# The weights of both MoEs laid out in DRAM by partition

### What does this kernel compute?

```python
# q, k, v: (4, 8, 768, 64); attention with 8 global and 96 local keys -> x: (3072, 512)
def moe(x, phi, w1, w2):        # soft: w1 (8, 512, 1024), w2 (8, 1024, 512), 32 slots
    logits = x @ phi
    d = softmax(logits, axis=0)
    slot_input = (d.T @ x).reshape(8, 4, 512)
    for e in range(8):
        slot_out[e] = np.maximum(slot_input[e] @ w1[e], 0.0) @ w2[e]
    return softmax(logits, axis=1) @ slot_out.reshape(32, 512)

def moe2(x, w_gate, w1, w2):    # top-1: each token goes to one of 8 experts, same weight shapes
    logits = x @ w_gate
    expert_idx, gate = argmax(logits, axis=1), softmax(logits)[expert_idx]
    for e in range(8):
        out[expert_idx == e] = gate * (np.maximum(x[expert_idx == e] @ w1[e], 0.0) @ w2[e])
```

### Which lines change?

The host puts each piece's rows in the order of the SBUF partition that they go to, so that a partition's 16 KB lie together in DRAM; the loads read them so. Before, a w2 piece took eight rows of 2 KB for each partition, and a w1 piece four rows of 4 KB. The slots, the queue, the order of the loads and what they wait for are the same, and so is what lands in SBUF. load_rows takes a half or a quarter of each partition's 16 KB (8 or 4 KB in a row).

```diff
--- before.py
+++ after.py
@@ -107,12 +107,7 @@
         def load_piece(sp, i, slot):
 
             second, g, k = PIECES[i]
-            if second:
-                w = w2_d[g * REP + k].rearrange("(c p) f -> p c f", p=P)
-            else:
-                w = w1_d[g * REP:(g + 1) * REP, k * P:(k + 1) * P, :].rearrange("e p f -> p e f")
-            sp.dma_start(slot.rearrange("p (c f) -> p c f", c=FC if second else REP), w
-                         ).then_inc(slot_loaded[i % NSLOT], 16)
+            sp.dma_start(slot, w2_d[g * REP + k] if second else w1_d[g * DC + k]).then_inc(slot_loaded[i % NSLOT], 16)
 
         c_stored = sem("c_stored")
         st_out = sem("st_out")
@@ -1447,18 +1442,18 @@
     def load_v2(sp, e, where, loaded):
 
         sp.dma_start(where.rearrange("p (c f) -> p c f", c=FC),
-                     v2_d[bass.ds(e, 1)].rearrange("a (c p) f -> p (a c) f", p=P)).then_inc(loaded, 16)
+                     v2_d[bass.ds(e, 1)].rearrange("a p (c f) -> p (a c) f", c=FC)).then_inc(loaded, 16)
 
     def load_v1(sp, e, later):
 
         sp.dma_start(first_weights(later).rearrange("p (c f) -> p c f", c=DC),
-                     v1_d[bass.ds(e, 1)].rearrange("a (c p) f -> p (a c) f", p=P)).then_inc(v1_loaded[later], 16)
+                     v1_d[bass.ds(e, 1)].rearrange("a p (c f) -> p (a c) f", c=DC)).then_inc(v1_loaded[later], 16)
 
     def load_rows(sp, e, chunks, loaded):
 
         n = chunks.stop - chunks.start
         sp.dma_start(w2l[:, 0, chunks.start * D:chunks.stop * D].bitcast(F32).rearrange("p (c f) -> p c f", c=n),
-                     v2_d[bass.ds(e, 1), chunks.start * P:chunks.stop * P].rearrange("a (c p) f -> p (a c) f", p=P)
+                     v2_d[bass.ds(e, 1), :, chunks.start * D:chunks.stop * D].rearrange("a p (c f) -> p (a c) f", c=n)
                      ).then_inc(loaded, 16)
 
     @block.sync
@@ -2156,6 +2151,13 @@
               "n": np.concatenate([words(inputs["n_global"]), words(inputs["n_local"])], axis=1)}
     for name in ("moe_phi", "moe_w1", "moe_w2", "moe2_w_gate", "moe2_w1", "moe2_w2"):
         arrays[name] = np.ascontiguousarray(inputs[name])
+    w1, w2 = arrays["moe_w1"], arrays["moe_w2"]
+    arrays["moe_w1"] = np.ascontiguousarray(w1.reshape(NE // REP, REP, DC, P, F).transpose(0, 2, 3, 1, 4)
+                                            ).reshape(NE // REP * DC, P, WSIZE)
+    arrays["moe_w2"] = np.ascontiguousarray(w2.reshape(NE, FC, P, D).transpose(0, 2, 1, 3)).reshape(NE, P, WSIZE)
+    for name, n in (("moe2_w1", DC), ("moe2_w2", FC)):
+        w = arrays[name]
+        arrays[name] = np.ascontiguousarray(w.reshape(NE, n, P, w.shape[2]).transpose(0, 2, 1, 3)).reshape(NE, P, WSIZE)
     nc = bacc.Bacc("TRN2", target_bir_lowering=False, num_devices=1)
     args = [nc.dram_tensor("in_" + n, a.shape, mybir.dt.from_np(a.dtype), kind="ExternalInput").ap()
             for n, a in arrays.items()]
```

### What did one profiled run look like?

The page is one execution under the profiler, slowest core; times in us unless marked ns, Lnnn a source line. Parts: engine busy times, 40 slices in busy tenths (PEclk is TensorE's granted clock), DMA queues, the critical chain, the costliest instruction groups (busy, mean ns, idle before and its releaser), DMA issues. The chain is left out here.

```text
span 432.3 us, 9517 instructions
## 1 busy us (share of the span) xinstructions
PE 412.6 (95%) x3096; PEld 344.4 (80%) x3097; DVE 235.9 (55%) x793; ACT 209.1 (48%) x412; POOL 208.0 (48%) x213
## 2 busy tenths in 40 slices
PE   8999999999999999989969989999999999999993
PEld 7899999999999998543315957688888888888883
DVE  6667777776777776566001759574333233333332
ACT  3887778878888874422010016273333333223332
POOL 4999999999999920020001020144433444333331
PEclk9999999999999999999998998999999999999998
DMA  7866989899977379589995379411111111111220
GB/s 226 295 225 246 402 345 397 341 380 323 364 273 247 91 248 379 217 303 360 389 387 180 99 292 335 164 61 38 61 61 61 61 61 36 58 54 57 53 44 28
DMA packets 29111, 89.09 MB, mean 206 GB/s; under 512 B 3408, under 2 KB 5968, under 8 KB 29072
## 3 DMA queue, kind: packets, MB, share of 16 engines
q1 hardware_dynamic: 25456, 78.47, 49.2%
q0 software_dynamic: 3296, 9.70, 7.1%
q10 hardware_dynamic: 320, 0.42, 0.4%
HBM read 80.72 MB, written 8.13 MB: 205 GB/s over the span
## 5 line engine op out<-in xcount | busy, mean ns | idle before, releaser
L543 ACT ACTIVATE shared<-shared,nm 128x256 f32<-128x256 f32 (+1 forms) x192 | 83.7, 484 | 30.0 <-DVE nm L656 29.9
L466 PE MATMUL O<-V,PTs 128*128 128x65 f32 x704 | 90.1, 269 | 0.0
L656 DVE CUSTOM_DVE_ANT_0 shared<-S,TA 128x256 f32<-128x256 f32 (+1 forms) x192 | 68.7, 396 | 34.4 <-PE S L439 32.3
L466 PEld LDWEIGHTS O<-V,PTs 128*128 128x128 f32 x704 | 86.5, 191 | 1.2 <-issue 1.0
L1668 PE MATMUL Yq<-w2h,hh 128*128 x200 | 80.4, 402 | 0.4 <-issue 0.4
L1669 PE MATMUL Yq<-w2l,hh 128*128 x200 | 78.8, 394 | 0.0
L1670 PE MATMUL Yq<-w2h,hl 128*128 x200 | 78.8, 394 | 0.0
L401 POOL TENSOR_TENSOR kl<-k_raw,kh 128x816 fp32r<-128x816 f32 x30 | 57.9, 1930 | 3.9 <-ACT kh L558 1.9
L1981 DVE SCALAR_TENSOR_TENSOR hl<-Gp,hh 128x512 fp32r<-128x512 f32 x56 | 37.8, 687 | 36.5 <-ACT hh L1781 36.5
L397 POOL TENSOR_TENSOR qs<-q_raw,qs 64x768 fp32r<-64x768 f32 x30 | 54.8, 1825 | 2.4
L448 PE MATMUL PT<-ident,shared 128*128 128x128 f32 x352 | 54.8, 274 | 0.0
(11 more groups left out here) (256 smaller groups left out, 555.9 us busy)
## 6 DMA issues: line engine op xcount, KB each, us to landing
mem<-in_moe_w SPq DMA_DIRECT2D x9, 2048.0 KB, 11.7
ext<-in_moe_w SPq DMA_DIRECT2D x6, 2048.0 KB, 15.4
V<-in_v SPq DMA_DIRECT2D x16, 715.0 KB, 6.7
k_raw<-in_k SPq DMA_DIRECT2D x13, 816.0 KB, 7.0
q_raw<-in_q SPq DMA_DIRECT2D x13, 768.0 KB, 4.5
xmem<-in_moe_w SPq DMA_DIRECT2D x2, 2048.0 KB, 7.9
w2h<-in_moe_w SPq DMA_DIRECT2D x1, 2048.0 KB, 10.0
w2l<-in_moe_w SPq DMA_DIRECT2D x1, 2048.0 KB, 15.9
```

What stands on the lines that cost most here:

```text
L466: mm = pe.matmul(O[grp % 2][:, at:at + VC], PTs[:, par, (h * kbs + kb) * P:(h * kbs + kb + 1) * P], V[buf][:, h, vb, :], start=(n == 0), s ...
L543: nc.scalar.activation(Pb[:, par, h, 0:width(g)], Pb[:, par, h, 0:width(g)], ACT.Exp, bias=nm[:, par, h:h + 1], scale=-1.0).then_inc(exp_d ...
L656: v.tensor_tensor_reduce(Pb[:, par, h, 0:w], S[par][h][:, 0:w], tab, -SCALE, HUGE, ALU.add, ALU.min, nm[:, par, h:h + 1]).then_inc(biased, 1)
```

### What were the times without the change?

| | before |
|---|---|
| median of three (lowest to highest), us | 433.49 (432.04 to 435.69) |
| the profiled execution's own time, us | 434.04 |
| its span, us | 432.3 |
| PE busy, us | 412.6 (95%) |
| DVE, ACT, POOL busy, us | 235.9, 209.1, 208.0 |
| DMA packets, MB | 29,111, 89.09 |
| packets under 8 KB | 29,072 |
| granted clock of TensorE | 0.988 |

### What happened to the run time?

The edit saved 0.92% of the run time.

| | before | after |
|---|---|---|
| median of 20 executions (lowest to highest), us | 433.97 (431.84 to 437.88) | 430.22 (428.41 to 434.21) |
| ratio to the kernel before, 95% interval | 1 | 0.9908 (0.9884 to 0.9931) |
| the profiled execution's own time, us | 434.04 | 431.96 |
| its span, us | 432.3 | 430.3 |
| PE busy, us | 412.6 | 412.6 |

By the ratio the change saves 0.9% of 434 us, 4.0 us (3.0 to 5.0 us); the medians are 3.8 us apart. The bytes and TensorE's work are the same; 12,543 packets fewer carry them.

A forecast was written before the change was run, and what follows sets the result against it. TensorE is busy 412.6 of 432.3 us, so layout acts only where it runs dry of weights; 1.6, 0.2 and 0.4 us saved, nothing in attention, sum to -2.2 us: 431.2 us, range 427.8 to 434.4.

The forecast's parts named there:

- Both terms for the soft MoE: End of the soft MoE: 1.6 us less for four second-layer pieces, perhaps 0.2 us for two first-layer pieces.
- the term for the top-1 MoE: Start of the second MoE: the 1.85 us wait for the first expert's first weights may shrink by 0.4 us.
- That full engines speed up with longer rows: Soft MoE's last pieces: full engines at 387 GB/s with 2 KB rows should reach about 418 with 16 KB rows.
- Four second-layer pieces: 1.6 us less: Before the soft MoE's last matmul group: 8.4 MB take 21.7 us at 387 GB/s, 20.1 us at 418.
- The two first-layer pieces: perhaps 0.2 us: Two first-layer pieces loaded before those four, in the same saturated stretch, give perhaps 0.2 us.
- The last group starts only because the last piece has then landed: End of the soft MoE: last expert matmuls start at 232.72 us at the last landing, so savings lie on the path.
- The wait for the second MoE's first weights may shrink by 0.4 us: Start of the second MoE: TensorE's wait of 1.85 us for the first expert's first weights may shrink by 0.4 us.
- The rival, small gathers held up behind long packets: Second MoE: token-row gathers wait behind longer packets, 2 to 4 us more, ending at 434 to 436; slower by over 1%: 0.08.

### Why was the prediction right, and where its sizes were off?

The prediction gave 431.2 us (427.8 to 434.4), 2.2 us less than before, and most of the chance to a change within 1%; the change brought 430.22 us, by the ratio 4.0 us less (3.0 to 5.0), 0.9%. The main cause of the measured gain is the one that it named: with packets of 16 KB in place of 2 and 4 KB, the last piece of the soft MoE's weights lands 2.8 us earlier (229.7 in place of 232.5 us), and the last group of expert matmuls, with the whole routing stage behind it, starts at 229.74 us in place of 232.72. It started at 229.79 us when the kernel ran again in a later measurement, and at 229.78 us with only the soft MoE's two arrays laid out anew; that kernel took 0.9944 (0.9915 to 0.9973) of the time of the kernel before. With only the top-1 MoE's arrays the group stayed at 233.09 us and the ratio was 0.9999 (0.9964 to 1.0034).

The mechanism was right, and nearly each size was off. Both terms for the soft MoE were too small, and the term for the top-1 MoE isn't shown. Of the 2.2 us forecast, 1.8 us went by the soft MoE's last landing, where about 2.9 us came; 4.0 us were measured in all. The measured time lies well inside a range that was 6.6 us wide. The landings in the profiled executions of the kernel before, the changed kernel and six variants tell the two soft terms apart (us, rounded; the pieces are loaded in order, the last two of w1, then the last four of w2):

| kernel | last w1 piece lands | last w2 piece lands | between them | last group starts |
|---|---|---|---|---|
| before | 210.0 | 232.5 | 22.5 | 232.72 |
| before, with more filler matmuls | 209.7 | 232.1 | 22.4 | 232.12 |
| only the top-1 MoE's arrays laid out anew | 210.4 | 232.8 | 22.4 | 233.09 |
| only the soft MoE's w2 laid out anew | 210.5 | 231.1 | 20.5 | 231.10 |
| changed, with w2 in packets of 2 KB | 209.4 | 231.8 | 22.4 | 232.06 |
| both arrays of the soft MoE laid out anew | 209.4 | 229.7 | 20.3 | 229.78 |
| changed | 209.2 | 229.7 | 20.5 | 229.74 |
| changed, run again | 209.2 | 229.8 | 20.5 | 229.79 |

Point by point:

- **That full engines speed up with longer rows: right, and it is the packet's size.** The last pieces moved at 387 GB/s in packets of 2 KB and at 429 GB/s in packets of 16 KB. With w2's rows side by side in DRAM but still in packets of 2 KB (256 unused bytes between them), the rate was 387 GB/s again and the kernel took 0.9988 (0.9963 to 1.0014) of the time. Per engine (a sixteenth of the rate) that is 85 ns for 2,048 bytes and 611 ns for 16,384 bytes; a line through both is an estimate of 9.5 ns for each packet and 27 bytes per ns. The Trainium skill, "DMA: Bandwidth & Descriptors", section "Where 436 GB/s comes from", puts the ceiling at 435 GB/s; 429 is just under it. The Trainium skill, "DMA: Bandwidth & Descriptors", section "Specifications", has full rate from 512 bytes on; here 2 KB packets on full engines got 387 GB/s and 16 KB packets 429, so the measurement decides against that.
- **"Four second-layer pieces: 1.6 us less" was too small.** It went by 418 GB/s for the new rate, taken from slices of attention in which rows of 4 to 6.5 KB moved (the best of them 435 GB/s, not 438); it was 429, with which the same sum gives 2.1 us. The last four w2 pieces took 22.4 to 22.5 us in each kernel with 2 KB packets and 20.3 to 20.5 us in each with 16 KB packets: about 2.0 us less, whatever w1 did.
- **"The two first-layer pieces: perhaps 0.2 us" was too small by a factor of three or more.** In the profiled pair the last of them landed 0.8 us earlier. Counted from the issue of the first of the two, it landed after 13.9 to 14.4 us in the four kernels with 4 KB rows and after 13.0 to 13.2 us in the four with 16 KB: 0.7 to 1.4 us. By the line above, 4 KB packets would cost 160 ns each, an estimate that gives 0.5 us for the two pieces; where the rest comes from isn't shown.
- **"The last group starts only because the last piece has then landed" holds but for 0.2 us.** Before, the group started 0.26 us after the landing, as a spell of half clock had slowed the matmuls ahead of it; after, 0.04 us. So 2.8 of the 3.0 us at the group are the landing.
- **"The wait for the second MoE's first weights may shrink by 0.4 us" isn't shown.** It was 1.85 us before and 1.27 us after; but 2.00 us with the top-1 arrays alone in the new layout, and 1.16 us with them in the old one beside the soft MoE's new ones. Over the eight executions of the table that load landed 7.7 to 9.0 us after its issue in the old layout and 8.1 to 9.1 us in the new one.
- **The rival, small gathers held up behind long packets: didn't come.** The gathers of the top-1 MoE land in 2.6 us at the median in both kernels; the first pair, beside the first expert's weights, in 3.1 us before and 2.7 us after, and the second pair in 5.8 us before and 4.0 us after.
- **The clock stood in no term.** In the profiled execution after, TensorE fell to half clock (1.2 GHz) right at the first top-1 matmuls, which took 3.43 us instead of 1.92. That is the 1.5 us which the profiled pair of spans (2.0 us apart) lacks of 3.55. Before, its first such spell had come after 3.50 us of idling, inside the wait for the last piece, where it cost 0.2 us. The Trainium skill, "TensorE: Matmul & The Clock Gate", section "What's actually happening", says that activity releases a throttle; the traces agree, as with 12 filler matmuls in the idle stretch of the kernel before the granted clock from 226 to 230 us was 1.00 in place of 0.69. That kernel's median clock was 0.994 against 0.988, and it took 0.9981 (0.9952 to 1.0010) of the time: a higher mean clock bought no time that is clear of the noise.

The 2.9 us at the last group lie just under the interval of the first measurement (3.0 to 5.0 us) and inside those of the later measurement (1.6 to 5.1 us) and of the soft arrays alone (1.2 to 3.7 us). Whether the missing 1 us is scatter of the first measurement, or the clock, which was 0.990 or more in 14 of its 20 executions, stays open: the clocks of the kernel before in that measurement aren't known but for the profiled one. In the later measurements the changed kernel had such a clock in 5 of 10 executions and the kernel before in 12 of 52. Part of that is the spell in the wait for the last piece: three of the four traced kernels with w2 in 2 KB packets had one there (the fourth had the fillers), and none of those with 16 KB packets did.

### What carries over to other kernels?

Where loads saturate the DMA engines and the next stage starts at the landing of the last one, lay the data out so that what goes to one partition is one long row: from 2 KB to 16 KB it raised the rate by a tenth (387 to 429 GB/s). Count all queued pieces in the saturated stretch, not only the ones whose rows are shortest, since each puts off the last landing. Where nothing waits for the loads, as during attention here, the same change gave nothing: at 219.5 us the two kernels were 0.06 us apart. In the top-1 MoE, where one wait of 0.7 to 2.1 us depends on a single load, no gain stood out of the scatter.

### What did the runs show of the hardware?

The issue of a load by the SyncE queue took longer when w2 moved in packets of 2 KB (1,024 to a load, with several loads outstanding). The two last loads, in the kernel before and then in the kernel after (timeline of the SyncE queue: start us, us from the first issue to the end of the last):
```profile
205.45 10.75 SPq L114 DMA_DIRECT2D ext<-in_moe_w  x2
```
```profile
205.28 2.04 SPq L110 DMA_DIRECT2D ext<-in_moe_w  x2
```
With 2 KB packets the last issue ends at 216.2 us, with 16 KB ones at 207.3 us; with w2 padded back to 2 KB packets the pair took 10.15 us again, and with w2 alone in 16 KB packets 2.04 us. The engines had work queued all the while (387 GB/s, share 104.6%), so it cost nothing here, but whatever else stood behind it in that queue would have come 9 us later.

The granted clock of an execution is no measure of what the clock costs it: raised from 0.988 to 0.994 by fillers in an idle stretch, it left the time unchanged within the interval (0.9952 to 1.0010), since the spell of half clock that went had lain in a wait for data.
